# Chunked attention into routed experts into a feed-forward layer: zero rows written during attention, overlapping last items, five routing groups, item 2 begun inside item 0

### Which function is being tuned?

```python
x = attention(q, k, v, mem_k, mem_v)      # 4 x 8 heads x 768 x 64: chunks of 32, 16 keys left, 8 right, 8 memory keys
x = x as [3072, 512]                      # a row for each token
logits = x @ w_gate + modality_bias[modality_id]          # 8 experts
e_idx = argmax(logits); gate_w = softmax(logits)[e_idx]
for e in range(8):                        # top-1 experts, 512 -> 1024 -> 512
    mask = e_idx == e
    out[mask] = gate_w[mask, None] * (relu(x[mask] @ w1[e]) @ w2[e])
h = out @ w_in                            # 512 -> 2048
return elu(h) @ w_out                     # 2048 -> 512
```

### What does the change do?

- Each expert's region gets 128 zero rows at its start during attention (tiles 4 to 11, on the queue of the tile loads), before anything is scattered; the writes after the counts are gone.
- An expert's last item starts at its row count less 128, so it overlaps the item ahead and both store the same rows.
- Attention is routed in five groups (8, 4, 4, 4, 4 tiles) instead of four (8, 8, 4, 4).
- Item 2's rows are turned in the middle of item 0's layer 2; its layer 1 stands around the turn of item 1, and item 1's layer 2 comes after it.
- ScalarE and VectorE take their steps for items 0 to 3 in another order.

```diff
-ROUTES = ((0, 8), (8, 8), (16, 4), (20, 4))
+ROUTES = ((0, 8), (8, 4), (12, 4), (16, 4), (20, 4))
-FIRST_ROUTE = 1
+FIRST_ROUTE = 2
-ROUTE_STEPS = (14, 16, 15, 14)
+ROUTE_STEPS = (14, 15, 14, 14, 14)
...
+        pad = W_high[:, 0:ROW]
...
         def _(sp):
             for g in range(N_TILES):
                 j = g % NBUF
+                if NBUF <= g < NBUF + E:
+                    e = g - NBUF
+                    if e == 0:
+                        sp.wait_ge(pad_zero, 1)
+                    sp.dma_start(xs[REGION * e:REGION * e + P, :], pad).then_inc(pads_written, 16)
...
-            sp.wait_ge(pads_known, 1)
-            for e in range(E):
-                row = sp.value_load(pad_row[0:1, e:e + 1], min_val=0, max_val=XS_ROWS - P)
-                sp.dma_start(xs[bass.ds(row, P), :], x[:, PAD_SLOT, :]).then_inc(pads_written, 16)
-            sp.wait_ge(pads_written, 16 * E)
...
+            nc.gpsimd.memset(pad, 0.0).then_inc(pad_zero, 1)
...
+            pool.wait_ge(pads_written, 16 * E)
             for b in range(N_ROUTES):
                 scatter(b)
...
-            def layer2(i, j, rank):
+            def layer2(i, j, rank, between=None):
...
-                layer2_part(j, offset_of(rank) + 2 * HALF, 0, KF).then_inc(layer2_done, 1)
+                if between is not None:
+                    layer2_part(j, offset_of(rank) + 2 * HALF, 0, KF // 2)
+                    between()
+                layer2_part(j, offset_of(rank) + 2 * HALF, 0 if between is None else KF // 2, KF).then_inc(layer2_done, 1)
...
-            layer2(0, 0, 0)
-            turn_h(1, 1)
-            layer2(1, 1, 0)
-            turn_rows(2, 0, 1)
+            layer2(0, 0, 0, between=lambda: turn_rows(2, 0, 1))
             pe.wait_ge(item_ranks_known, 1)
             items = items_of(pe)
-            rank = rank_of(2)
-            pe.wait_ge(split_done, 2 * PIECES * rank + PIECES)
-            pe.wait_ge(xh_ready, 3)
-            pe.wait_ge(xl_ready, 3)
-            layer1(0, offset_of(rank), 0)
-            layer1(0, offset_of(rank), 1)
-            turn_rows(3, 1, 1)
+            item(2, 0, 1, before_rank=0)
...
             high_x(0, 0)
+            act.wait_ge(pads_written, 16 * E)
             high_w(0)
             weigh(N_ROUTES - 1)
             high_w(1)
             relu(0, 0, 0)
-            high_w(2)
             relu(0, 0, 1)
             high_x(1, 1)
+            high_w(2)
             high_w(3)
             relu(1, 1, 0)
             high_h(0)
             relu(1, 1, 1)
+            high_x(2, 0)
+            relu(2, 0, 0)
             high_h(1)
-            high_x(2, 0)
+            relu(2, 0, 1)
+            high_x(3, 1)
...
+            c.link(nc.vector.tensor_scalar(row_last, n_e, -float(P), 0.0, ALU.add, ALU.max))
+            c.link(nc.vector.tensor_tensor(row_last, row_last, region_row, ALU.add))
...
-            c.link(nc.vector.tensor_scalar(at_live, item_id[:, :, 0], n_items, None, ALU.is_lt))
-            c.link(nc.vector.tensor_tensor(at_live, at_live, item_at, ALU.mult))
-            nc.vector.tensor_tensor(item_row, it_sum, at_live, ALU.add).then_inc(rows_known, 1)
+            c.link(nc.vector.tensor_tensor(passed, begun, over_items(row_last), ALU.mult))
+            c.link(nc.vector.tensor_reduce(it_last, passed, AX.X, ALU.add))
+            c.link(nc.vector.tensor_tensor(it_sum, it_sum, item_at, ALU.add))
+            nc.vector.tensor_tensor(item_row, it_sum, it_last, ALU.min).then_inc(rows_known, 1)
+            c.link(nc.vector.tensor_tensor(it_last, it_sum, it_last, ALU.min))
...
             nc.vector.tensor_copy(item_rank, it_sum).then_inc(item_ranks_known, 1)
+            low_x(2, 0)
...
-            low_h(1)
...
             take_y(0, 0)
-            low_x(2, 0)
+            low_h(1)
             low_x(3, 1)
             take_y(1, 1)
```

More of the change, by code:

```diff
@@ L67 @@
 MEM_COLS = 16340
-PAD_SLOT = 5
 Q_COLS = PAIRS * P
@@ L140, in w_out_piece, with program @@
             w_out[PER * P * n:PER * P * (n + 1), :].rearrange("(k p) f -> p k f", p=P))
-def program(nc, args, out, dram, mem, mem_r, W_plain, raw, W, staging):
+def program(nc, args, out, dram, mem, mem_r, W_plain, raw, W_high, W, staging):
     qk, v, modality, w_gate, modality_bias, w1, w2, w_in, w_out = args
@@ L170, in program @@
         rank_expert, rank_end, live = (fixed.take(n)[0:1].bitcast(I32) for n in (E, E + 1, 2))
-        pad_row = fixed.take(E)[0:1].bitcast(I32)
+        pad = W_high[:, 0:ROW]
         first_expert, first_row = (fixed.take(1)[0:1].bitcast(I32) for n in range(2))
@@ L207, in program @@
         ones_row, region_row, n_row, pick_vote = (consts.take(E)[0:1] for n in range(4))
-        pick_max, pick_vmax, tiles_first, pick_e, n_items = (consts.take(1)[0:1] for n in range(5))
+        pick_max, pick_vmax, tiles_first, pick_e = (consts.take(1)[0:1] for n in range(4))
         n_e, tiles_e, tiles_rest, end_rest, end_e, start_e, end_n, n_rest = (consts.take(E)[0:1] for n in range(8))
-        row_off, dst_off, used, used_rest, rank_incl, rank_e, rk_e, first_part = (consts.take(E)[0:1] for n in range(8))
+        row_off, row_last, dst_off, used, used_rest, rank_incl, rank_e, rk_e, first_part = (consts.take(E)[0:1] for n in range(9))
         rk_end = consts.take(E + 1)[0:1]
         multiples, more = (consts.take(E, N_TILES)[0:1] for n in range(2))
-        item_at, at_live = (consts.take(TABLE)[0:1] for n in range(2))
+        item_at, it_last = (consts.take(TABLE)[0:1] for n in range(2))
         item_id, begun, passed = (consts.take(TABLE, E)[0:1] for n in range(3))
@@ L272, in program @@
         scattered = [sem(f"scattered{n}") for n in range(X_BUFS)]
-        pads_known, pads_written = sem("pads_known"), sem("pads_written")
+        pad_zero, pads_written = sem("pad_zero"), sem("pads_written")
         counted, pick, first_known, tables = sem("counted"), sem("pick"), sem("first_known"), sem("tables")
@@ L932, in _ @@
             store(0)
-            relu(2, 0, 0)
-            relu(2, 0, 1)
-            high_x(3, 1)
             with act.Fori(1, N_ITEMS // 2 + 1) as m:
@@ L1166, in _ @@
             c.link(nc.vector.tensor_copy(n_e, n_ps[0:1, :]))
-            nc.vector.tensor_tensor(pad_row, n_e, region_row, ALU.add).then_inc(pads_known, 1)
             c.link(nc.vector.tensor_tensor(more, n_e.unsqueeze(2).to_broadcast([1, E, N_TILES]), multiples, ALU.is_gt))
@@ L1173, in _ @@
             c.link(nc.vector.tensor_tensor_scan(end_rest, ones_row, tiles_rest, 0.0, ALU.mult, ALU.add))
-            c.link(nc.vector.tensor_scalar(n_items, end_rest[:, E - 1:E], tiles_first, None, ALU.add))
             nc.vector.tensor_scalar(live[:, 0:1], end_rest[:, E - 1:E], tiles_first, None, ALU.add).then_inc(live_known, 1)
@@ L1235, in _ @@
             c.link(nc.vector.tensor_tensor(end_n, end_n, n_e, ALU.subtract))
-            c.link(nc.vector.scalar_tensor_tensor(dst_off, start_e, -float(P), end_n, ALU.mult, ALU.add))
+            c.link(nc.vector.tensor_tensor(dst_off, end_n, region_row, ALU.subtract))
             dve.wait_ge(item_ranks_known, 1)
@@ L1239, in _ @@
             c.link(nc.vector.tensor_reduce(it_sum, passed, AX.X, ALU.add))
-            nc.vector.tensor_tensor(item_dst, it_sum, item_at, ALU.add).then_inc(dst_known, 1)
+            nc.vector.tensor_tensor(item_dst, it_sum, it_last, ALU.add).then_inc(dst_known, 1)
             def item(i, j):
@@ L1330, in build @@
         staging = [ctx.enter_context(nc.sbuf_tensor(f"staging{j}", [P, PIECE], F32)) for j in range(2)]
-        program(nc, args, out, dram, mem, mem_r, parts[0], (parts[2], parts[4]), W, staging)
+        program(nc, args, out, dram, mem, mem_r, parts[0], (parts[2], parts[4]), parts[1], W, staging)
 _INS = ["qk", "v", "moe_modality_id", "moe_w_gate", "moe_modality_bias", "moe_w1", "moe_w2", "moe2_w_in", "moe2_w_out"]
```

### What does the profiler show before the change?

How to read it: one execution, slowest core, us unless ns; L and a number is a source line. 1 busy time by engine, 2 the same in 40 slices (tenths; PEclk the granted TensorE clock), 3 DMA queues, 4 the chain that set the end, 5 groups by cost and what they waited for, 6 DMA issues and landing times.

```text
span 1028.4 us, 16483 instructions
## 1 busy us (share of the span) xinstructions
PE 983.7 (96%) x5904; PEld 808.5 (79%) x5905; DVE 445.8 (43%) x794; ACT 266.7 (26%) x458; POOL 176.4 (17%) x124
## 2 busy tenths in 40 slices
PE   6999788999999999989999999999999999999995
PEld 5988666888888888867888888888888888888884
DVE  5677661222222222235554544545454454545443
ACT  2444322222222222221222222222222222222220
POOL 4032329000372900055000100100010010001001
PEclk9999889999999999998999999999999999999998
DMA  8999664311133521212000101100110100001001
GB/s 292 313 338 337 239 203 134 123 41 43 45 128 122 163 82 41 82 61 93 1 23 19 41 1 42 37 5 1 41 41 0 41 20 20 0 0 41 1 1 41
DMA packets 30285, 84.72 MB, mean 82 GB/s; under 512 B 4512, under 2 KB 4512, under 8 KB 30240
## 3 DMA queue, kind: packets, MB, share of 16 engines
q1 hardware_dynamic: 17488, 47.83, 14.2%
q0 software_dynamic: 8192, 29.39, 8.6%
q10 hardware_dynamic: 4560, 6.88, 1.8%
HBM read 62.54 MB, written 21.54 MB: 82 GB/s over the span
## 4 chain that ended last, share of the span: by engine, by line
PE 91%; DVE 2%; DMA 2%; issue 1%; ACT 1%; POOL 1%; SPq 0%; DVEq 0%; POOLq 0%; ACTq 0%
PE duo L788 9%; PE duo L789 9%; PE duo L790 9%; PE solo L677 5%; PE solo L679 5%; PE solo L678 5%; PE duo L661 5%; PE duo L663 5%; PE duo L662 5%; PE solo L796 4%; PE duo L798 4%; PE solo L798 4%; PE duo L796 4%; PE solo L797 4%; PE duo L797 4%; PE duo L670 2%
## 5 line engine op out<-in xcount | busy, mean ns | idle before, releaser
L788 PE MATMUL duo<-mem_r,W 128*128 128x512 f32 x384 | 154.2, 402 | 2.3 <-DVE mem L1300 2.3
L789 PE MATMUL duo<-mem_r,W 128*128 128x512 f32 x384 | 152.2, 396 | 0.0
L790 PE MATMUL duo<-mem_r,W 128*128 128x512 f32 x384 | 151.4, 394 | 0.0
L963 ACT ACTIVATE mem<-mem 128x512 f32<-128x512 f32 x96 | 60.7, 632 | 285.7 <-DVE mem L1295 285.7
L1295 DVE TENSOR_SCALAR mem<-duo 128x512 f32<-128x512 f32 x96 | 66.3, 690 | 135.6 <-PE duo L790 135.2
L523 POOL DMA_INDIRECT out<-staging,mem x24 | 23.4, 974 | 515.0 <-DVE staging L1286 511.0
L1302 DVE TENSOR_TENSOR mem_r<-mem,mem_r 128x512 fp32r<-128x512 f32 x96 | 66.6, 694 | 66.9 <-ACT mem_r L965 66.9
L965 ACT ACTIVATE mem_r<-mem 128x512 fp32r<-128x512 f32 x96 | 60.6, 632 | 122.2 <-DVE mem L1300 122.2
L677 PE MATMUL solo<-W,mem_r 128*128 (+1 forms) x208 | 86.1, 414 | 3.6 <-issue 2.9
L661 PE MATMUL duo<-W,mem_r 128*128 (+1 forms) x200 | 81.6, 408 | 6.9 <-DVE mem_r L1136 6.9
L788 PEld LDWEIGHTS duo<-mem_r,W 128*128 128x128 f32 x384 | 72.8, 190 | 19.1 <-issue 2.8
(11 more groups left out here) (193 smaller groups left out, 1489.4 us busy)
## 6 DMA issues: line engine op xcount, KB each, us to landing
W_plain<-in_qk SPq DMA_DIRECT2D x48, 312.0 KB, 5.1
W_plain<-in_v SPq DMA_DIRECT2D x48, 260.0 KB, 4.6
staging<-in_moe_w POOLq DMA_DIRECT2D x8, 1024.0 KB, 7.2
mem<-xs SPq DMA_DIRECT2D x27, 257.0 KB, 2.7
ys<-mem ACTq DMA_DIRECT2D x26, 256.5 KB, 3.7
mem<-ys SPq DMA_DIRECT2D x6, 1026.0 KB, 5.3
W_plain<-in_moe_w SPq DMA_DIRECT2D x4, 1024.0 KB, 10.4
staging<-in_moe_w_in POOLq DMA_DIRECT2D x4, 1024.0 KB, 7.1
```

The lines of the kernel that those rows point to most:

```text
L788: nc.tensor.matmul(psA[f % 2], w_in_at(0, kk, f), gxh[j][:, kk, :], start=(kk == 0), stop=False)
L789: nc.tensor.matmul(psA[f % 2], w_in_at(0, kk, f), gxl[j][:, kk, :], start=False, stop=False)
L790: done = nc.tensor.matmul(psA[f % 2], w_in_at(1, kk, f), gxh[j][:, kk, :], start=False, stop=(kk == KD - 1))
```

### How fast was the old version?

| | before |
|---|---|
| time, median of 3 (lowest to highest) | 1032.3 us (1031.64 to 1032.51) |
| profiled execution, its time / its span | 1030.18 / 1028.4 us |
| TensorE (PE) busy | 983.7 us, 96% |
| VectorE (DVE) / ScalarE (ACT) / GpSimd (POOL) busy | 445.8 / 266.7 / 176.4 us |
| mean granted TensorE clock | 0.982 |
| chain of work that ended last: TensorE's share | 91% |
| moved by DMA | 84.72 MB |

### Faster or slower?

The edit hardly moved the run time (+0.49%).

The change made the kernel slower: 1037.37 us, median of 13 runs (1029.19 to 1040.13), against 1031.36 us, median of 13 runs of the kernel before (1027.66 to 1035.47). The ratio is 1.0049, 95% interval 1.0031 to 1.0067.

A forecast was written before the change was run, and what follows sets the result against it. TensorE was taken to bound the kernel. Gains 2.4 + 3.5 + 1.5 + 0.2 + 0.75 = 8.4 us, less 2 us for routing and writes, gave 6.4 us net: likeliest 1025.9 us, range 1022.5 to 1030.0.

The forecast's parts named there:

- The price of the early writes: In attention: eight writes of 263 KB among the tile loads mostly fit, prefetch hides part; charged 1 us.
- the fifth routing group: In attention: a fifth routing round adds about 1 us.
- The passage between items 0 and 3: From attention into the expert items, where TensorE stands still: the new order and earlier first rows gain 8.4 us.
- The wait of 0.75 us for the first rows: At 114 us: the first rows' load stands behind four scatters instead of eight, which frees 0.75 us.
- the gap of 2.42 us ahead of item 1's layer 2: Before item 1's layer 2: item 2's layer 1, moved there, fills TensorE's gap of 2.42 us.
- the waits ahead of items 2 and 3: In layer 1: waits for VectorE's low halves ahead of items 2 and 3 go, 3.5 us.
- item 1's early start: ScalarE's new order brings item 1's layer 1 forward about 1.3 us; VectorE's low half holds it, so 0.2 us counted.
- The strongest way to a slower kernel: Pads delay loads behind them in the queue by 1.2 us each, 9.4 us in all: 1034.3 us; slower 0.04.

### Why was the prediction wrong?

The prediction was 1025.9 us, 6.4 us faster than the 1032.3 us given for the kernel before; the kernel became 0.49% slower (1037.37 against 1031.36 us).

**Main cause: a placement that the sum did not contain.** The change drops a table of eight columns that stood ahead of the large SBUF buffers, and so moves these by 32 bytes. TensorE then ran its steady matmuls more slowly. The kernel before, with this shift alone, took 1038.40 us, ratio 1.0069 (1.0050 to 1.0088), some 7 us more; the change with eight unused columns in the table's place took 1029.42 us, ratio 0.9988 (0.9969 to 1.0007) instead of 1.0049. In the last stage 500 us held 2,176 matmul records instead of 2,198, 1% fewer, at the same granted clock of 1.00, and the stage took 543.9 instead of 538.9 us; the items, by 958 against 963 records in 200 us, 0.5% more. The prediction put all that lies behind item 3 at nothing, as unchanged work. That step failed: the instructions there are the same, their operands' addresses are not. Between the forecast of -6.4 us and the measured +5.0 us lie 11.4 us; the shift makes 6.3 us of them (1.0049 against 0.9988) to 7.1 us (1.0069).

**The price of the early writes was mis-sized.** The prediction charged 1 us for eight writes of 263 KB in attention ("most fits, and four tiles of prefetch hide part"), and 1 us for the fifth routing group. The kernel before with these eight writes added took 1035.46 us, ratio 1.0057, some 5.9 us (3.7 to 8.0). The prediction looked at whether the tile loads fit. What came late instead was something without a semaphore, the blocks of TensorE's own instructions (last section): TensorE stood in gaps without a releaser, 7.9 us in the profiled execution of the change against 0.6 us before, and around the end of the longest, 1.98 us, the granted clock was 0.51. In the kernel before with the writes added the gaps were 3.4 us, and its profiled execution was 3.5 us longer than that of the kernel before. How long the gaps are differs from execution to execution: with all eight writes kept, other profiled executions show 0.4 to 3.4 us, with one or none 0.2 to 2.2 us. So the price is shown by the times; that it consists of these gaps alone is argued.

In the changed kernel itself the price came out smaller. With seven of the eight writes left out it took 3.3 us less (1.0017, 0.9996 to 1.0037, instead of 1.0049), with four routing groups instead of five 2.8 us less (1.0022, 1.0002 to 1.0041), with both 4.2 us less (1.0008, 0.9987 to 1.0029), each difference uncertain by about 3 us. So writes and group together cost about 4 us there, where 2 us were charged; for neither alone do these runs settle a price in that kernel.

**The passage between items 0 and 3 went as forecast.** Of 8.4 us forecast, 0.75 us lay ahead of the turn of item 0's rows and 7.7 us behind it. From there to item 3's layer 1 the profiled execution took 43.2 instead of 51.7 us, 8.6 us less; in four other kernels with the new order 43.2 to 45.1 us, and in two more with the old order 52.0 and 53.0 us. The wait of 0.75 us for the first rows is gone, the gap of 2.42 us ahead of item 1's layer 2 is gone, and so are the waits ahead of items 2 and 3. VectorE did hold item 1's early start back: layer 2 of item 0 waited 1.07 us for the low half, so of 1.3 us little was left.

**The sum, redone:** -8.6 us in the passage (profiled executions), +7.1 us (ratio 1.0069) by the shift, +5.9 us (ratio 1.0057) by the early writes: +4.4 us, and measured +5.0 us (0.0049 of 1031; 3.2 to 6.9). Without the shift it is -2.7 us, and measured -1.2 us (-3.2 to +0.7), so the forecast of -6.4 us would have missed even then. That the sum closes shows the sizes and not each term: by the other executions the passage gained 6.7 to 8.6 us, and by the changed kernel writes and group cost about 4 us. What is left for the fifth group lies within the intervals.

The strongest way to a slower kernel, that the writes delay the loads behind them by 9.4 us, named the right lines but not the way: with the writes added to the kernel before, no wait on a tile load was among TensorE's waits from 20 to 112 us, nor in the change from 20 to 124 us, and the price was 5.9 us. With the passage's gain that alone would not have made the kernel slower.

### What carries over to other kernels?

Where buffers are cut one behind the other out of one large tensor, adding or removing a small table moves all that follow: fix the places of the large operands first, and compare the count of matmuls, or their time from start to start, in an equal window of a steady stage before and after any change. A gain in one passage is to be looked for at its end, by the start of the first work that is common to both, and then again at the end of the kernel; if it shrinks between the two, look for the cause where nothing was edited, too. Traffic that is moved into a stage with busy DMA engines is priced by adding it alone to the old kernel and by taking it out of the new one: here that gave 5.9 us for eight writes and 3.3 us for seven.

### What did the runs show of the hardware?

In these kernels TensorE's steady rate depended on where its buffers begin. By the order in which the buffers are cut, the first large one begins at byte 1,408 of the tensor before and at 1,376 after; some later buffers begin at an odd number of 4-byte words in both. The granted clock was 1.00 in both, and no gap shows. From start to start the matmuls of the up product took 232.7 ns in the three kernels with the one placement and 235.6 to 235.7 ns in the five with the other, those of the down product 232.0 and 233.7 ns. The weights stand in a tensor of their own (`W`) that did not move; the other operand of each of these matmuls did. Whether the reading of that operand is slower, or something that other engines do in the moved buffers holds TensorE up, and which placements are good, was not tried: the runs compare two placements. The Trainium skill, "SBUF — State Buffer", section "Operand start alignment", says that an operand has to start at a multiple of its element size. Both placements do; that they differ by 1% in the steady stage is what these runs add.

The gaps without a releaser in attention lie at regular places of the program, and the traces show what came just ahead of their ends. Counted in all of TensorE's records (matmuls, weight loads and those of its sequencer), 449, 705, 962, 1729, 3010, 3522 and 3779 had begun ahead of the seven gaps of the change: distances of 256, 257, 767, 1281, 512 and 257, about 1, 1, 3, 5, 2 and 1 times 256. The two gaps of the kernel before stand at 3010 and 3777. Each of the two traces holds 31 packets of 16,384 bytes on a queue of instructions; the page's row of it (packets, MB, share) is the same for both:

```profile
q8 instruction: 31, 0.51, 0.2%
```

The eight traces have 25 such gaps of 0.15 us or more in attention, and each ends 1.2 to 1.7 us after one of these packets had landed: the packet ahead of 90.93 us in the change landed at 89.50 us. In no trace did a block of 256 begin sooner than 1.2 us after its packet, and where the packet came earlier (2.1 us ahead, at 705 in the kernel before) there is no gap. So TensorE waited there for its own instructions, as far as 25 gaps out of 25 can show it. At 962 the packet began 2.5 us after the block ahead of it had begun in the kernel before, and 5.8 us after it in the change. The Trainium skill, "Runtime: NRT & Kernel Launch", section "Instruction fetch mechanics", says that instructions are fetched in blocks of 256 over a DMA queue and that crossing a block is mostly hidden. The traces agree with such blocks; hidden the crossings were not, at 0.55 to 1.98 us each, in windows in which the DMA engines were 0.95 to 0.99 busy. What makes a packet late in one execution and not in another stays open: the change with the eight unused columns had all eight writes and DMA engines 0.97 to 1.00 busy from 20 to 100 us, and one such gap, of 0.44 us.
